# Linear attention and two MLPs in one kernel: the start-up reworked, and each chunk's attention issued as one block of small matmuls

## The diff under test

- **Start-up.** For tiles 0 to 3 no `tt` is loaded. PE transposes r and k from `nat` (`transposed`), and `decay` reads the result from PSUM in two halves. POOL's products go to a buffer of their own, so that r stays intact. The powers of w are built in 128/2 steps, the other half by one multiplication, and their copies are made by ACT. Six `stay_warm` matmuls instead of 24 stand first, and 56 others between the steps that follow. The k·v of the four tiles is not a part of `attend` any more: it comes after all four, tiles 0 and 2 before the first MLP step, 1 and 3 after it. The first weight unit is rounded to its high half by POOL.
- **Scores** are computed by quarters of 32 key rows, and only from the quarter's first token on: 32, 64, 96 or 128 columns wide. Each is a matmul over 64 rows with 32 weight columns. In every second pair of heads the tokens of k and v are reversed, so that the wide quarters lie in other columns of the array; the mask then has two triangles and is applied in two halves. PSUM is zeroed once.
- **k·v** is sixteen matmuls of 32 weight columns and 48 columns instead of four of 128 and 112.
- **Excursions.** `slot_at(i, n)` is n = 1, 4, 7, 10; there PE does `score(T + 1)`, `attend(T)` and `key_value(T)` in one piece. The k·v of T waits for the mask of T + 1, whose scores lie in the same PSUM tile.
- **End.** `first2` of the last step is issued one step earlier, and four steps instead of three use `second2_low_last`.

```diff
-NATW = C + H * HP + PAIRS * VW
-WARM_UP = 24
+RK = H * HP
+NATW = 2 * RK + PAIRS * VW
+WARM_UP = 6
...
-        def scores_at(i, n):
-            return TPB * (i + 1) + n // 3 if i < BLOCKS - 1 and n < 12 and n % 3 == 0 else None
...
+        def slot_at(i, n):
+
+            return TPB * (i + 1) + n // 3 if 0 <= i < BLOCKS - 1 and n % 3 == 1 and 0 <= n < 12 else None
...
+        def diagonal_at(i, n):
+            T = slot_at(i, n + 1)
+            return T + 1 if T is not None and T + 1 < TILES else None
...
             def load_tile(T):
-                before = T - 2 if T > 5 else T - 4
-                if before < LAST_KV:
-                    sp.wait_ge(s_kv, before + 1)
+                before = T - 2
+                if before < TPB:
+                    sp.wait_ge(s_sc, before + 1)
                 else:
                     sp.wait_ge(s_y, before + 1)
                 load_tt(T)
+                if T < TPB + 2:
+                    sp.wait_ge(s_kv, kv_count(T - TPB))
+                elif before < LAST_KV:
+                    sp.wait_ge(s_kv, kv_count(before))
                 load_nat(T)
...
+            load_tile(TPB)
+            load_tile(TPB + 1)
+            for n in range(3, UNITS):
+                load_unit1(n)
             for T in range(6, TILES):
                 load_tile(T)
...
                 for a in range(PAIRS):
-                    for g in range(2):
-                        rows = slice(HP * g, HP * g + HP)
-                        mm = pe.matmul(dst[:, 512 * g + P * a:512 * g + P * a + P], kT[rows, a, :], rT[rows, a, :],
-                                       start=True, stop=True)
+                    for quad in (3, 2, 1, 0):
+                        first = 32 * quad if a % 2 == 0 else 96 - 32 * quad
+                        for g in range(2):
+                            rows, to = slice(HP * g, HP * g + HP), 512 * g + P * a
+                            mm = pe.matmul(dst[32 * quad:32 * quad + 32, to + first:to + P],
+                                           kT[rows, a, 32 * quad:32 * quad + 32], rT[rows, a, first:P],
+                                           start=True, stop=True)
                 mm.then_inc(s_sc, 1)
...
+            def key_value(T):
+                if T >= LAST_KV:
+                    return
+                pe.wait_ge(s_scm, 2 * (T + 1 if T < TPB else T + 2))
+                pe.wait_ge(s_kd, kv_count(T))
...
-                    if scores_at(i, n) is not None:
-                        score(scores_at(i, n))
-                    if y_at(i, n) is not None:
-                        attend(y_at(i, n))
+                    T = slot_at(i, n)
+                    if m == 0:
+                        score(TPB)
+                    if T is not None:
+                        if T + 1 < TILES:
+                            score(T + 1)
+                        attend(T)
+                        key_value(T)
                     second1(m)
...
-                if m + LAG < STEPS:
+                if m + LAG < STEPS - 1:
                     first2(m + LAG)
+                    if m + LAG == STEPS - 2:
+                        first2(STEPS - 1)
+                if m + LAG < STEPS - 1:
                     second2(m)
```

More of the change, by code:

```diff
@@ L91, in build @@
         ident = own.take(P)
-        state = [own.take(PAIRS * 2 * D).rearrange("p (a e) -> p a e", a=PAIRS) for _ in range(B)]
+        state_all = own.take(B * PAIRS * 2 * D)
+        state = [x.rearrange("p (a e) -> p a e", a=PAIRS) for x in
+                 (state_all[:, b * PAIRS * 2 * D:(b + 1) * PAIRS * 2 * D] for b in range(B))]
         scores = [own.take(H * P).rearrange("p (g a t) -> p g a t", g=2, a=PAIRS) for _ in range(2)]
@@ L398, in diagonal @@
                 for h in range(H):
-                    ins = act.activation(scores[T % 2][:, h % 2, h // 2, :], ident, ACT.Copy,
+                    eye = ident[:, ::-1] if (h // 2) % 2 else ident
+                    ins = act.activation(scores[T % 2][:, h % 2, h // 2, :], eye, ACT.Copy,
                                          scale=c_sum[T % 2][:, h:h + 1])
@@ L553, in product3, with stay_warm, transposed @@
                 return pe.matmul(dst, wl, xh, start=False, stop=last)
-            def stay_warm(count):
+            def stay_warm(count, bank):
                 for _ in range(count):
-                    pe.matmul(hid34[:, 512:512 + P], ident, ident, start=True, stop=True)
+                    pe.matmul(bank[:, 0:P], ident, ident, start=True, stop=True)
+            def transposed(T):
+                pe.wait_ge(s_nat[set_of(T)], 16)
+                rk = set_nat[set_of(T)][:, 0:2 * RK]
+                for half in range(2):
+                    after(pe, s_dec, 2 * (T - 1) + half + 1)
+                    for a in range(PAIRS):
+                        at = 512 * half + P * a
+                        if half == 0 and a % 2:
+                            mm = pe.matmul(hid34[:, at:at + P], rk[:, at:at + P], ident[:, ::-1], start=True, stop=True)
+                        else:
+                            mm = pe.transpose(hid34[:, at:at + P], rk[:, at:at + P], ident)
+                    mm.then_inc(s_tr, 1)
@@ L811, in _ @@
[L811 to L818 removed]
+                dve.wait_ge(s_setup, 2 * i + 2)
@@ L831, in _ @@
-            decay(3)
-            bonus(3)
-            update_state(2)
+            mask(3)
             x_low(2)
-            mask(3)
-            update_state(3)
             x_low(3)
+            dve.wait_ge(s_const, 7)
+            update_state(KV_FIRST[0])
+            act1(0)
+            update_state(KV_FIRST[1])
+            update_state(KV_FIRST[2])
+            act1(1)
+            update_state(KV_FIRST[3])
+            act1(2)
             split_lo(0, 2)
-            for m in range(LAG):
-                act1(m)
@@ L903, in _ @@
                     split_x2(i + 1, SPLIT_X2_AT[n])
-def feature_order():
-    order = []
-    for a in range(PAIRS):
-        for side in range(2):
-            order += [(2 * a + side) * D + d for d in range(32)]
-        for side in range(2):
-            order += [(2 * a + side) * D + 32 + d for d in range(16)]
-    return order
 def kernel(**inputs):
```

366 lines of the change are left out of this document (211 added, 155 removed).

## What the kernel has to compute

```python
for t in range(S):                                   # _attn_ref: B, H, S, D = 4, 8, 768, 48
    cur = np.einsum('bhd,bhe->bhde', u[None] * kt, vt)
    y[:, :, t] = np.einsum('bhd,bhde->bhe', rt, state + cur)
    state = w[None, :, :, None] * state + np.einsum('bhd,bhe->bhde', kt, vt)
...
h = x @ w_in; r = np.maximum(h, 0.0); return (r * r) @ w_out     # _moe_ref, 384 -> 2048 -> 384
...
h = x @ w_in; g = h - np.tanh(h); return g @ w_out               # _moe2_ref, the same sizes
```

## Baseline

| | us |
|---|---|
| median of 3 runs (lowest, highest) | 921.73 (920.44, 923.01) |
| the profiled execution, its own time | 922.49 |
| its span from first to last instruction | 920.7 |
| PE busy in the span | 896.6 (97%) |

### Profiler output for the unedited kernel

How to read it: one execution, slowest core, us unless ns; L and a number is a source line. 1 busy time by engine, 2 the same in 40 slices (tenths; PEclk the granted TensorE clock), 3 DMA queues, 4 the chain that set the end, 5 groups by cost and what they waited for, 6 DMA issues and landing times.

```text
span 920.7 us, 13868 instructions
## 1 busy us (share of the span) xinstructions
PE 896.6 (97%) x5340; PEld 736.9 (80%) x5340; DVE 591.2 (64%) x789; ACT 453.1 (49%) x852; POOL 477.1 (52%) x370
## 2 busy tenths in 40 slices
PE   5789999999999999999999999999999999999997
PEld 5668788888888888888888878888888888888886
DVE  6358736545563555445346668778787787787775
ACT  3333414222231322323124477777777777777774
POOL 5543434525443442433225776666666666666664
PEclk9799999999999999999999999999999999999999
DMA  6253111120311112020212200000000000000000
GB/s 254 107 206 140 53 54 54 58 103 1 106 54 54 53 54 106 1 92 16 103 35 69 68 1 1 35 1 1 34 1 1 35 1 0 36 1 1 35 0 35
DMA packets 12162, 47.49 MB, mean 52 GB/s; under 512 B 1472, under 2 KB 1600, under 8 KB 12096
## 3 DMA queue, kind: packets, MB, share of 16 engines
q1 hardware_dynamic: 12096, 46.60, 13.8%
HBM read 41.88 MB, written 4.72 MB: 51 GB/s over the span
## 4 chain that ended last, share of the span: by engine, by line
PE 82%; DVE 8%; POOL 4%; ACT 3%; issue 2%; DMA 1%; ACTq 0%; DVEq 0%; POOLq 0%
PE acc L551 13%; PE acc L553 12%; PE acc L552 12%; PE hid L551 9%; PE hid L552 9%; PE hid L553 9%; PE sc L552 3%; PE sc L553 3%; PE sc L551 3%; PE sc L569 2%; PE y L597 2%; PE sc L605 2%; PE y L583 2%; POOL area L340 1%; DVE area L847 1%
## 5 line engine op out<-in xcount | busy, mean ns | idle before, releaser
L329 POOL TENSOR_TENSOR g_l<-g_f,g_h 128x512 fp32r<-128x512 f32 x96 | 131.6, 1372 | 278.1 <-ACT g_h L413 278.1
L551 PE MATMUL acc<-g_h,wout_h 128*128 128x512 f32 x567 | 225.8, 398 | 0.6 <-POOL g_l L345 0.5
L553 PE MATMUL acc<-g_h,wout_l 128*128 128x512 f32 x567 | 221.9, 391 | 0.0
L552 PE MATMUL acc<-g_l,wout_h 128*128 128x512 f32 x567 | 221.4, 391 | 0.0
L413 ACT ACTIVATE g_h<-g_f 128x512 fp32r<-128x512 f32 x96 | 60.7, 632 | 315.8 <-DVE g_f L790 299.4
L340 POOL TENSOR_TENSOR area<-area 128x512 f32<-128x512 f32 x96 | 125.8, 1311 | 104.6 <-ACT area L431 104.6
L788 DVE TENSOR_SCALAR g_f<-hid 128x512 f32<-128x512 f32 x96 | 66.2, 690 | 164.4 <-PE hid L553 161.5
L551 PE MATMUL hid<-x_h,win_h 128*128 128x512 f32 x432 | 168.5, 390 | 1.2 <-DVE g_f L788 1.2
L552 PE MATMUL hid<-x_l,win_h 128*128 128x512 f32 x432 | 168.1, 389 | 0.0
L553 PE MATMUL hid<-x_h,win_l 128*128 128x512 f32 x432 | 168.0, 389 | 0.0
L345 POOL TENSOR_TENSOR g_l<-g_f,g_h 128x512 fp32r<-128x512 f32 x96 | 128.4, 1338 | 33.6 <-ACT g_h L446 33.6
(11 more groups left out here) (110 smaller groups left out, 1169.7 us busy)
## 6 DMA issues: line engine op xcount, KB each, us to landing
x2T<-in_nat SPq DMA_DIRECT2D x13, 672.0 KB, 5.8
area<-in_nat SPq DMA_DIRECT2D x11, 672.0 KB, 4.9
x2T<-in_tt SPq DMA_DIRECT2D x12, 512.0 KB, 3.8
area<-in_tt SPq DMA_DIRECT2D x11, 512.0 KB, 3.6
out<-x2T SPq DMA_DIRECT2D x18, 256.0 KB, 2.2
x2T<-in_win SPq DMA_DIRECT2D x4, 768.0 KB, 7.7
x2T<-in_wout SPq DMA_DIRECT2D x4, 768.0 KB, 5.0
area<-in_win SPq DMA_DIRECT2D x4, 768.0 KB, 4.4
```

The costliest lines, as they stand in the source:

```text
L329: pool.tensor_tensor(g_l[:, m % 4, :], g_f[:, m % 2, :], g_h[:, m % 4, :].bitcast(F32), ALU.subtract).then_inc(s_gl1, 1)
L551: pe.matmul(dst, wh, xh, start=first, stop=False)
L552: pe.matmul(dst, wh, xl, start=False, stop=False)
L553: return pe.matmul(dst, wl, xh, start=False, stop=last)
```

## Timing with the edit

Run time went down by 1.5%.

The changed kernel takes 908.62 us (median of four, 906.48 to 908.90) against 921.60 for the kernel before on the same chip (920.44 to 923.01): a ratio of 0.9853, with a 95% interval of 0.9833 to 0.9874. The forecast was 898, so the sign and the range hold, and the gain is 13 us where 24 were expected. The profiled execution took 908.9 us, of which 907.1 are its span: 13.6 less than the span in the earlier trace rows. One execution of the study, of combined_unit4_later, ran at a mean granted clock of 0.849 and took 979.96 us; it is left out of that kernel's ratio, though not of its median.

What follows compares the result with a forecast made beforehand. PE, busy 97% of the span, was taken to bound the kernel. Loop 14.5, start-up 8.5 and end 0.9 made 23.9 us off the profiled 922.49: 898.6, median 898, range 884 to 913 (the forecast's own 888 to 906).

Steps and rivals of the forecast that it cites:

- Score, k·v, excursion: Each loop tile: score 0.58 us, k·v 0.34, each plus 0.20 for changing shape; the excursion 2.96 against 3.85.
- Rival A: Score and k·v: starting binds at 0.027 us a record, excursion 4.64 us, 935 in all, slower; chance 0.09.
- the rule that the forecast set beside it: Small matmuls in score, attend and k·v: starts never below about 25 ns apart, so the excursion would be 4.5 us.
- The wait for the mask costs nothing: Loop, k·v of T on the mask of T + 1: costed at nothing; each 0.1 us DVE is late costs 1.5.
- a tie: Loop: DVE's mask is done at 1.75 us, and PE has 1.75 us of work in that time.
- The end: Last step: its `first2` comes 2 us earlier, so PE's 0.90 us wait for the last g goes.
- the warm-ups, not the chain, set the length: Start-up: masks come 1 to 2 us ahead of each `attend`; PE's work sums to 25.6, MLP starts near 32 us.
- Rival C: Start-up keeps its length: the clock drops, 56 `stay_warm` take 0.22 us more each, 12.3; 910 in all; chance 0.15.
- The four waits, 0.4, 3.2, 1.1 and 2.0: PE after the MLP's start: waits in us for tile 3's low half, `score(4)`, `score(5)` and tile 4's k·v.
- the third activation, the low half of unit 2 and a decay, 3.2: Start-up, DVE's queue ahead of `score(4)`: PE waits 3.2 us behind these three, against 1.91 at the same place before.
- Tile 6 pays: Tile 6's loads stand behind weight unit 7, so tile 5's k·v waits about 4.3 us; start-up gain 8.5, not 12.8.

Runs made afterwards that it cites:

- combined_unit4_later: The combined kernel with DVE's low half of unit 4 one step later, behind the mask of tile 6: 894.94 us, ratio 0.9707.
- full_scores: The changed kernel with scores again as eight matmuls of 128 by 128: 910.94 us, ratio 0.9884.
- longer_mask: The changed kernel with DVE copying the second half of the mask once more in the slots of tiles 6 to 23: 919.06 us, ratio 0.9966.
- end_undone: The changed kernel with the order of the last steps as before: 908.17 us, ratio 0.9855.
- unit1_earlier: The changed kernel with tile 6's loads ahead of weight unit 7 and ACT's high half of unit 1 ahead of the third diagonal: 900.16 us, ratio 0.9764.
- tile6_before_unit7: The changed kernel with the loads of tile 6 issued ahead of weight unit 7 in SP's queue: 901.28 us, ratio 0.9774.
- combined: The changed kernel with the edits of unit1_earlier and fewer_warmups together: 894.15 us, ratio 0.9702.
- fewer_warmups: The changed kernel with six start-up groups of eight `stay_warm` halved, 24 matmuls fewer: 903.22 us, ratio 0.9797.

## Review

### Why the prediction was right in sign and half as large

The gain is 10.6 us short of the forecast. By the account of the span 4.7 are lost up to tile 5's scores, 3.8 in the excursion of tile 5, 2.1 by the half clock behind it and 2.3 in the slots of the later tiles; 2.3 that were not forecast came back. The points below go through the prediction's steps.

**Score, k·v, excursion: right.** 0.87 us with the change back against 0.78, 0.48 with it against 0.54, 3.05 in all against 2.96. Rival A, a limit on starts at 0.027 us a record, is out: 64 records in 0.87 us are 14 ns each, and full_scores, with a quarter of the records, is slower. In the k·v at 305.60 the 32 records start 11 ns apart on the mean, most of them 6 or 7 ns behind the one before. As two records make one float32 matmul, that is 22 ns a matmul. Here a row decides against the rule that the forecast set beside it: the floor of about 25 ns, which the Trainium skill gives in "TensorE: Matmul & The Clock Gate", section "Wait — 56ns, not 53.3ns?", would make the score 1.6 us. What the Trainium skill gives on the same page for packing small matmuls, about 4 ns from one tile's start to the next, is the nearer one. No run here shows what the floor is within one tile.

**The wait for the mask costs nothing: right as a tie.** It takes 0.05 us a slot, and longer_mask shows that each further 0.1 us would have been 1.5 us in the loop, as written.

**The end: right,** 0.9 us in the trace.

**"the warm-ups, not the chain, set the length": right, but the MLP began at 35.0 instead of 32.** The sum was 6 + 25.6 = 31.6, so 3.4 us are missing. Of these 2.4 are the clock: the forecast had full clock from 5 us on, and it rose at 10.44. From the first transposing to the first score it takes 5.88 us here and 3.48 in end_undone, where the clock rose at 5.24; from there to the first MLP matmul it is 23.71 in both. The rest: four scores at 0.87 where 0.6 was taken, 1.1; 0.5 for a low half of x; and the first `nat` 0.6 earlier than assumed. Rival C in its form, the clock falling among the warm-ups, did not happen: the trace has no fall from 10.44 to 47.98, and the attends run at full pace.

**The four waits, 0.4, 3.2, 1.1 and 2.0: their sum right (6.0 against 6.7), by luck, their places not.** It came as one wait of 5.6 ahead of `score(4)` (5.8 with the change of shape), in which the later ones were used up; the k·v of tile 4 waits 0.2. And with so long a wait the granted clock fell to 0.50, from 47.98 to 54.81 us, which costs 0.5 us in the score and 1.6 in the MLP matmuls behind it. The forecast had put the clock behind its waits at nothing. The step that failed first is the walk along DVE, "the third activation, the low half of unit 2 and a decay, 3.2", which took durations from the earlier trace rows, where each `decay` had begun before POOL's next operation did. Here POOL is at work already: the squares took 1.75, 1.62 and 1.14 us for 0.69, and the decay 2.28 for 1.2, together 3.5 us late. unit1_earlier took one of those overlaps away and the wait fell by 0.9; the other overlaps were not taken away one by one, so that for them the 3.5 is read from the trace. The Trainium skill says it in "SBUF — State Buffer", section "SBUF: two separate sides": a DVE operation with two SBUF inputs and a GpSimd one that reads SBUF exclude each other, and whichever starts first keeps the shared ports for its whole instruction. The trace agrees, by the ends of the squares above; and L888, whose one input is the PSUM bank `hid`, stays at 0.69 throughout.

**Tile 6 pays, "about 4.3 us": the mechanism right, the size 8.0, and 2.1 more of half clock.** The chain of issue was as described, unit 3's low half, unit 7, tile 6. Undersized were the links: `nat` took 6.55 us for 5.8, and behind the sum stood two halves for which the forecast had no price, ACT's high half of unit 4 behind the activation and DVE's low half ahead of the mask, 79 to 82 us. tile6_before_unit7 shows the first part: 7.3 us came back at once, 5.2 of them the wait. combined_unit4_later shows the second: with unit 4's low half behind the mask the wait of 2.5 us in combined falls to 0.5. The failed step: the mask was priced by its own length, 1.4, and not by what stands ahead of it in DVE's queue.

**Not foreseen, and a gain.** The MLP matmul behind an excursion starts its successor 0.34 us later instead of 0.227. There were 40 such changes in the loop, now 20. Over the intervals between neighbouring MLP matmuls from 100 to 440 us the excess falls from 3.9 us to 2.3: 1.6.

**Open.** The 0.8 us of the slot of tile 6, "issue" in the waits, is shown by no experiment alone: it is in some kernels with 64 score records (0.8 in the changed one and in tile6_before_unit7, 0.5 in end_undone) and not in others (longer_mask, fewer_warmups, combined). Nor was it tried what makes the clock at the start rise early or late.

### What to carry to other kernels

When many small matmuls lie in different tiles of the array, count the columns of the fullest tile, and not the records; then look at what their release was hiding. Price a queue, not an instruction: at each new wait walk the queue of the engine that releases it and of SP, with everything that stands ahead, and take DVE's durations from a place where POOL is as busy as it will be there. Waits of 5.6 and 7.5 us on PE cost their length and then some 2 us of half clock each, one of 2.3 us still 1.4; warm-up matmuls paid where DVE leaves gaps, and half as many were enough here.

### What the hardware showed that was not expected

- Records in different tiles start 14 ns apart on the mean over a whole score (64 in 0.87 us, the change of shape included), and 11 ns apart over a k·v (32 records of 48 columns).
- DVE and POOL lengthen each other: a 128x512 square 0.69 us alone and 1.14 to 1.75 with POOL beside it, a `decay` 1.21 and 2.28, and POOL's own products 1.0 and 1.99.
- The granted clock rose for the first time at 4.70 us in longer_mask, 5.24 in end_undone and 8.91 to 11.29 in the other profiles of the changed kernel and its variants, which are the same code up to the first score. Matmuls of 128 columns stand 0.21 us apart before it and 0.11 behind it. It is worth up to 2.4 us of the span, and a view reads 1.00 ahead of the first record, whatever the pace.
